# Turning a kernel's probabilities on VectorE in squares of 32, for the last three of five attention tiles

## The chip, the core and the metric

The kernel runs on one core of a Trainium2 chip. The metric is the device time of one execution, in microseconds (us), as the median of several runs. Names of engines: PE is TensorE's matrix multiplication, PEld its weight load, DVE is VectorE, ACT is ScalarE, POOL is GpSimd, SP is SyncE.

## What is computed

Sliding-window attention (4 batches, 8 heads, 576 positions, 64 values a head, window 64) is followed by two feed-forward parts. All is float32.

```
rel = pos[:, None] - pos[None, :]
mask = (rel >= 0) & (rel < window)                       # window = 64
scores = np.where(mask, scale * np.matmul(q, k.transpose(0, 1, 3, 2)), -1000000000.0)
attn = np.exp(scores - np.max(scores, axis=-1, keepdims=True))
attn = attn / (np.sum(attn, axis=-1, keepdims=True) + 1e-09)
x = np.matmul(attn, v)                                   # heads side by side: 2304 tokens x 512
h = np.maximum(np.maximum(x @ w1, x @ w2), x @ w3)       # 512 -> 768
x = h @ w_out                                            # 768 -> 512
h = x @ w_in                                             # 512 -> 2048
g = np.where(h >= 1, h, np.where(h <= -1, 0.0, (h + 1) ** 2 / 4))
out = g @ w_out2                                         # 2048 -> 512
```

## The kernel before

The 2304 tokens are cut into nine tiles of 256, and these into five attention tiles of 1, 2, 2, 2 and 2 (`PIECES`). In each attention tile a *pair* is two heads, so there are four pairs a tile, 20 in all (n = 0 to 19); a *step* is a pair in one piece of 256 tokens, 36 in all (s = 0 to 35). Pairs 8 to 19 are the last three attention tiles; their steps are 12 to 35, two to a pair.

A step goes through all engines. TensorE makes the scores of a pair (`score`, L514). VectorE adds the mask and takes the row maxima (`maxima`, L878), which writes the step's four blocks of 128 x 128 into one of four slots of `prob`. A row of such a block is a query; the rows are two blocks of 64 queries and the 128 columns are the keys of that block's window. ScalarE takes the exponents in place with their sums (`exponents`, L669) and adds a small constant (`safe_sum`, L678). VectorE takes the reciprocal (`invert`, L884), and GpSimd multiplies the step's 512 columns with it (`normalize`, L1053). In the kernel before, TensorE then turns the four blocks against an identity into the bank `p_in` (`probs`, L523), ScalarE copies this to one of four slots of `pT` (`p_copy`, L684), and TensorE multiplies with v (`values`, L538), which makes the pair's part of x, transposed, in the bank `o_ps`. ScalarE rounds this to a high part (`x_hi_of`) and VectorE makes the low part (`x_lo_of`, L865).

Beside the attention of one tile runs layer 1 (x by w1, w2, w3) of the tile before it: 18 groups a tile, 90 in all. A group is 4 x 3 products of 512 columns (256 in the first tile) into one of two accumulators, even groups the one and odd groups the other (`layer1`, L566). The first six groups of a tile are copied out by ScalarE (L694), the other twelve are compared with what stands there by VectorE (L898); either one frees the accumulator (`acc_free`) for the group two later. Groups 18 to 35 belong to the second tile, 36 to 53 to the third, 54 to 71 to the fourth; they run beside the attention of the third, fourth and fifth tile. Groups 72 to 89 have no attention beside them. The layers after that (L600, L627, L647) are not touched.

Each engine works through a queue of its own in order. What stands where is set ahead of time by a planner, `in_order`: for the beginning the order is written out by hand (`FIRST`); after that each kind of work gets a due time in units of groups (`place`, `spot`, with `SPREAD` for where a tile's pairs lie, `LEAD` for how many pairs ahead the scores are made, `LAG` for how far ahead of the values the turnings stand, and `AROUND` for each engine's offset), and the queue is sorted by it.

Of the kernel before, what the change touches and what calls it, by code (L numbers as in the profile page):

```python
# [49 lines left out]
SPAN = WINDOW + BLK  # L50
# [10 lines left out]
PAIRS = H // 2  # L61
# [4 lines left out]
STEP = [(a, u, part) for a in range(L1_TILES) for u in range(PAIRS) for part in range(PIECES[a])]  # L66
ALL_STEPS = len(STEP)
ALL_PAIRS = PAIRS * L1_TILES
PAIR_OF = [PAIRS * a + u for a, u, _ in STEP]
# [8 lines left out]
PROBS = 4  # L78

# [24 lines left out]
def steps_of(n):  # L108

    a, u = divmod(n, PAIRS)  # L110
    return step_at(a, u, 0), step_at(a, u + 1, 0)
# [37 lines left out]
LOADED_BY_ACT = "q0 mask0 q1"  # L149
GROUP = [0.53 if n == 1 else 1.0 for n in PIECES]  # L150
LAYER1_AT = [GROUPS * sum(GROUP[:t]) for t in range(L1_TILES)]
SPREAD = {1: (3.1, 0.92), 2: (3.84, 1.35), 3: (3.93, 2.3), 4: (0.41, 2.66)}
LEAD = {1: 2, 2: 1, 3: 2, 4: 2}
LAG = {1: (1.26, 0.62), 2: (2.06, 0.98), 3: (3.84, 1.26), 4: (2.9, 1.73)}
AROUND = {
    "SP": {"k": ("score", -5.0), "q": ("score", -5.05), "v": ("values", -5.0)},
    "PE": {"score": ("score", 0.01), "probs": ("probs", 0.0), "values": ("values", 0.0)},
    "ACT": {"exp": ("score", 0.4), "safe": ("score", 1.0), "p": ("probs", 0.2), "x_hi": ("values", 0.3)},
    "DVE": {"max": ("score", -0.2), "invert": ("score", 0.9), "x_lo": ("values", 0.5)},
    "POOL": {"norm": ("score", 1.0)},  # L160
}

STEP_APART = 0.8
OF_PAIRS = ("k", "q", "score", "values", "x_hi", "x_lo")
GROUP_AT = {"PE": 0.5, "ACT": 1.05, "DVE": 1.05}


def spot(n):

    a, u = divmod(n, PAIRS)  # L170
    if a == 0:
        return float(n - PAIRS)
    first, last = SPREAD[a]
    return LAYER1_AT[a - 1] + first + (GROUPS * GROUP[a - 1] - last - first) * u / (PAIRS - 1)


def place(kind, i, near):

    n, part = (i, 0) if kind in OF_PAIRS else (PAIR_OF[i], STEP[i][2])
    if near == "score":  # L180
        return spot(n - LEAD[n // PAIRS]) + STEP_APART * part
    return spot(n) - (LAG[n // PAIRS][part] if near == "probs" else 0)
# [3 lines left out]
    return [(word.rstrip("0123456789"), int(word[len(word.rstrip("0123456789")):])) for word in text.split()]  # L186


def in_order(engine):
    words = words_of(FIRST[engine])  # L190
    begun = set(words)
    later = []
    for kind, (near, around) in AROUND[engine].items():
        at = -math.inf

        for i in range(PAIRS, ALL_PAIRS if kind in OF_PAIRS else ALL_STEPS):
            at = max(at, place(kind, i, near) + around)
            if (kind, i) not in begun:
                later.append((at, kind, i))
    for gr in range(GROUPS * L1_TILES if engine in GROUP_AT else 0):  # L200
        if engine == "PE" and gr < EARLY:
            continue
        mine = {"PE": range(GROUPS), "ACT": range(C1), "DVE": range(C1, GROUPS)}[engine]
        if gr % GROUPS in mine and ("group", gr) not in begun:
            t = gr // GROUPS
            later.append((LAYER1_AT[t] + GROUP[t] * (gr % GROUPS + GROUP_AT[engine]), "group", gr))
    return words + [(kind, i) for _, kind, i in sorted(later)]
# [31 lines left out]
def attention_mlp_kernel(nc, q, k, v, w1, w2, w3, w_out, w34_dram, masks, out):  # L239
    ctx = ExitStack()  # L240

    def sem(name):
        return ctx.enter_context(nc.semaphore(name))
# [11 lines left out]
    xT, at = place("xT", [P, 2, 2, KC, MOST], F32R, X_AT)  # L255


    q2, at = place("q2", [P, BUFS, MOST], F32, at)
    k2, at = place("k2", [P, BUFS, KEYS], F32, at)
    v2, at = place("v2", [P, V_BUFS, NB, P], F32, at)  # L260
    prob, at = place("prob", [P, PROBS, NB, SPAN], F32, at)
    pT, at = place("pT", [P, PROBS, NB * P], F32, at)
    mask, at = place("mask", [P, 3, SPAN], F32, at)
    ident, at = place("ident", [P, P], F32, at)
    tiny, at = place("tiny", [P, 8], F32, at)
    neg_max, at = place("neg_max", [P, PROBS, NB], F32, at)
    row_sum, at = place("row_sum", [P, PROBS, NB], F32, at)
    safe, at = place("safe", [P, PROBS, NB], F32, at)
# [4 lines left out]
    wo1, at = place("wo1", [P, 2, C1, DM], F32R, A_AT)  # L273
    h1s, H1S_END = place("h1s", [P, 2, 2, C1, MTOK], F32R, at)
    RAW_AT = H1S_END + 4 * MTOK // 3
    stage, at = place("stage", [P, 3 * 2 * DM], F32, RAW_AT)
# [49 lines left out]
    scored, maxed, exped = sem("scored"), sem("maxed"), sem("exped")  # L326
    sum_safe, inverted, normed = sem("sum_safe"), sem("inverted"), sem("normed")
    p_turned, p_copied, valued = sem("p_turned"), sem("p_copied"), sem("valued")
    x_hi, x_lo = sem("x_hi"), sem("x_lo")
    l1_done = sem("l1_done")  # L330
    acc_free = [sem("acc_free0"), sem("acc_free1")]
# [20 lines left out]
    def after(eng, s, count):  # L352

        if not isinstance(count, int) or count > 0:
            eng.wait_ge(s, count)
# [18 lines left out]
    def half_of(i):  # L374

        return slice(i * D, (i + 1) * D)

    def x_side(a):

# [124 lines left out]
    def _(pe):  # L504
# [21 lines left out]
        def values(n):  # L526
            first, end = steps_of(n)
            for s in range(first, end):
                pe.wait_ge(v_in[s % V_BUFS], 16 * (s // V_BUFS + 1))
            pe.wait_ge(p_copied, end)  # L530
            after(pe, x_lo, n)
            for s in range(first, end):
                for b in range(NB):

                    for h in range(2):
                        to = ((s - first) * NB + b) * BLK
                        at = (b // 2 * 2 + h) * P + b % 2 * BLK
                        mm = pe.matmul(o_ps[half_of(h), to:to + BLK], v2[:, s % V_BUFS, b, half_of(h)],  # L538
                                       pT[:, s % PROBS, at:at + BLK], start=True, stop=True, skip_group_check=True)
            mm.then_inc(valued, 1)  # L540
# [110 lines left out]
        for g_at in range(PERIODS + 1):  # L651
            n = 0
# [209 lines left out]
    def _(dve):  # L862
# [4 lines left out]
        def maxima(s):  # L867
            if s == 0:
                dve.wait_ge(mask_in, 16)
            after(dve, p_turned, s - PROBS + 1)  # L870
            n, part = PAIR_OF[s], STEP[s][2]
            dve.wait_ge(scored, n + 1)
            for i in range(NB):
                x, h = divmod(i, 2)
                first = begins_at(s)
                of = 0 if first is None or first // 2 != x else 1 + first % 2
                at = part * TOK + x * SPAN
                dve.tensor_tensor_reduce(prob[:, s % PROBS, i, :], scores_in[n % 2][:, h, at:at + SPAN], mask[:, of, :],  # L878
                                         -SCALE, BIG, ALU.add, ALU.min, neg_max[:, s % PROBS, i:i + 1]).then_inc(maxed, 1)

        def invert(s):
            dve.wait_ge(sum_safe, s + 1)
            after(dve, normed, s - PROBS + 1)
            dve.reciprocal(row_inv[:, s % PROBS, :], safe[:, s % PROBS, :]).then_inc(inverted, 1)  # L884
# [17 lines left out]
        for kind, i in in_order("DVE"):  # L902
            if kind == "max":
                maxima(i)
            elif kind == "invert":
                invert(i)
            elif kind == "x_lo":
                x_lo_of(i)
            elif kind == "w_lo":
                weights_lo(*divmod(i, KC))  # L910
            elif kind == "group":
                layer1(*divmod(i, GROUPS))
# [277 lines left out]
```

## Time and profile before

| what | value |
|---|---|
| time, median of 3 runs | 745.41 us (745.23 to 747.02) |
| span of the profiled execution, first to last instruction | 743.4 us |
| TensorE busy | 736.2 us, 99% |
| VectorE busy | 302.1 us, 41% |
| ScalarE busy | 329.9 us, 44% |
| GpSimd busy | 309.0 us, 42% |
| granted TensorE clock | 1.000 |

The profiled execution's own time is known by its span alone; the median of the runs is 2.0 us longer. Busy times are sums over the whole span, in which different stretches have different limits, so the stretch of the attention has to be read by itself: the chain of work that ended last tells which engine's work follows on which, and the timeline of each engine when its instructions began. A matmul's duration overlaps with that of the next, so a run of matmuls is read from its first start to the next work's start, as the chain does.

### The profile page before, as it was taken

The numbers are of one execution on the slowest core, as the hardware profiler recorded it, in microseconds if no ns is written. First come the engines' busy times: TensorE is split into PE (matmuls) and PEld (weight loads), VectorE is DVE, ScalarE is ACT, GpSimd is POOL, SyncE is SP. The second block draws the span as 40 slices with busy tenths as digits, with TensorE's granted clock in tenths as the row PEclk, the third lists the DMA queues.
The fourth block names the chain that finished last, engine by engine and source line by source line (L and its number), as shares of the span: only waits on it lengthen the run. The fifth ranks groups of instructions, "written<-read, shape, count | busy, mean of one in ns | idle before, by whom it ended". The sixth has DMA issues, their size and how long they took to land.

```text
span 743.4 us, 12661 instructions
## 1 busy us (share of the span) xinstructions
PE 736.2 (99%) x4706; PEld 653.0 (88%) x4706; DVE 302.1 (41%) x746; ACT 329.9 (44%) x795; POOL 309.0 (42%) x237
## 2 busy tenths in 40 slices
PE   8999999999999999999999999999999999999998
PEld 6998888888888888999999889989899898999986
DVE  5642242243222024353147522645644453266334
ACT  6854444354520201454255543474554455245332
POOL 4631121111110520565068752676774376267321
PEclk9999999999999999999999999999999999999999
DMA  9842221221002100110011020011210004001302
GB/s 339 299 158 82 99 89 59 63 86 39 21 0 86 57 1 0 57 56 0 0 57 58 0 86 1 1 72 42 79 64 2 1 0 152 19 2 57 114 0 86
DMA packets 24040, 46.18 MB, mean 62 GB/s; under 512 B 2224, under 2 KB 3632, under 8 KB 23984
## 3 DMA queue, kind: packets, MB, share of 16 engines
q1 hardware_dynamic: 23552, 44.97, 17.7%
q8 instruction: 36, 0.59, 0.3%
q10 hardware_dynamic: 432, 0.46, 0.2%
q14 instruction: 20, 0.16, 0.1%
HBM read 37.55 MB, written 7.86 MB: 61 GB/s over the span
## 4 chain that ended last, share of the span: by engine, by line
PE 96%; ACT 2%; DVE 1%; DMA 1%; issue 0%; POOL 0%; ACTq 0%; DVEq 0%
PE wide L566 29%; PE wide L647 26%; PE bank L627 24%; PE wide L600 10%; PE bank L538 2%; PE wide L514 2%; PE bank L523 2%; ACT prob L669 1%; PE wide L551 1%; DMA q<-q_dram 1%; DVE part_in L994 0%; ACT pT L684 0%; DVE prob L878 0%; POOL prob L1053 0%; ACT safe L678 0%
## 5 line engine op out<-in xcount | busy, mean ns | idle before, releaser
L566 PE MATMUL wide<-xT,w 128*128 128x512 f32 (+1 forms) x1032 | 228.4, 377 | 0.0
L566 PEld LDWEIGHTS wide<-xT,w 128*128 128x128 f32 x1032 | 180.5, 188 | 34.3 <-issue 1.7
L647 PE MATMUL wide<-w4s,gT 128*128 128x512 f32 x864 | 205.6, 391 | 0.0
L647 PEld LDWEIGHTS wide<-w4s,gT 128*128 128x128 f32 x864 | 161.4, 188 | 32.1 <-POOL gT L1045 0.5
L1045 POOL TENSOR_TENSOR gT<-g,gT 128x384 fp32r<-128x384 f32 x96 | 111.3, 1169 | 175.4 <-ACT gT L664 175.4
L627 PE MATMUL bank<-yT,w3s 128*128 128x384 f32 x1008 | 183.5, 336 | 0.0
L627 PEld LDWEIGHTS bank<-yT,w3s 128*128 128x128 f32 x1008 | 177.1, 188 | 4.1 <-DVE g L986 0.3
L968 DVE TENSOR_TENSOR pu<-bank,pu 128x384 f32<-128x384 f32 x72 | 40.1, 557 | 174.9 <-PE bank L627 173.0
L1053 POOL TENSOR_TENSOR prob<-prob,row_inv 128x512 f32<-128x512 f32 x36 | 38.1, 1063 | 152.7 <-DVE row_inv L884 152.6
L791 ACT ACTIVATE g_sq<-g_sq,half 128x384 f32<-128x384 f32 x96 | 58.9, 616 | 85.4 <-DVE g_sq L980 83.4
L898 DVE TENSOR_TENSOR h<-wide,h 128x512 f32<-128x512 f32 (+1 forms) x60 | 38.1, 634 | 94.1 <-PE wide L566 93.9
L600 PE MATMUL wide<-h1s,wo 128*128 x432 | 75.1, 334 | 0.0
L600 PEld LDWEIGHTS wide<-h1s,wo 128*128 128x128 f32 x432 | 74.9, 188 | 0.1
L787 ACT ACTIVATE pu<-bank 128x384 f32<-128x384 f32 x72 | 34.5, 479 | 80.9 <-PE bank L627 80.8
L878 DVE CUSTOM_DVE_ANT_0 prob<-wide,mask 128x128 f32<-128x128 f32 x144 | 32.9, 285 | 72.1 <-PE wide L514 72.1
L669 ACT ACTIVATE prob<-prob,neg_max 128x128 f32<-128x128 f32 x144 | 55.9, 391 | 11.2 <-DVE neg_max L878 11.0
L986 DVE TENSOR_TENSOR g<-pu,g_sq 128x384 f32<-128x384 f32 x72 | 47.9, 666 | 21.6 <-ACT g_sq L791 21.6
L664 ACT ACTIVATE gT<-g 128x384 fp32r<-128x384 f32 x96 | 47.2, 516 | 14.8 <-DVE g L986 14.6
L684 ACT ACTIVATE pT<-bank 128x512 f32<-128x512 f32 x36 | 21.4, 595 | 65.2 <-PE bank L523 65.0
L1045 POOL TENSOR_TENSOR yT<-t_sums,yT 128x768 fp32r<-128x768 f32 x20 | 38.4, 1936 | 7.1 <-ACT yT L664 7.1
L694 ACT ACTIVATE h<-wide 128x512 f32<-128x512 f32 (+1 forms) x30 | 16.4, 552 | 38.2 <-PE wide L566 37.9
L980 DVE TENSOR_SCALAR g_sq<-pu 128x384 f32<-128x384 f32 x72 | 31.0, 432 | 2.4
(56 smaller groups left out, 538.6 us busy)
## 6 DMA issues: line engine op xcount, KB each, us to landing
v<-v_dram SPq DMA_DIRECT2D x36, 256.0 KB, 4.0
raw<-w_dram SPq DMA_DIRECT2D x16, 512.0 KB, 3.6
h<-moe_w_dram SPq DMA_DIRECT2D x12, 384.0 KB, 6.5
k<-k_dram SPq DMA_DIRECT2D x16, 288.0 KB, 5.1
q<-q_dram SPq DMA_DIRECT2D x16, 256.0 KB, 4.5
part_dram<-o_sb SPq DMA_DIRECT2D x12, 256.0 KB, 2.0
part_in<-part_dram SPq DMA_DIRECT2D x2, 1536.0 KB, 6.8
out_dram<-part_in SPq DMA_DIRECT2D x11, 256.0 KB, 2.0
```

The source lines that it names most:

```text
L566: mm = pe.matmul(acc[bank][:, cols], w123[:, wp, w, kc, c * P:(c + 1) * P], xT[:, x_side(t), xp, kc, 0:TOKENS[t]], start=(kc == x == 0), s ...
L600: mm = pe.matmul(acc[c % 2][:, 0:MTOK], wo1[:, wp, kc, c * P:(c + 1) * P], h1s[:, of(t, 1), hp, kc, :].rearrange("p a n -> p (a n)"), star ...
L627: mm = pe.matmul(bank[:, 0:MTOK], w3s[j % HALF_F][:, wp, W_OF[m], kc * P:(kc + 1) * P], yT[:, m, yp, kc, :], start=(m in (0, 1, 3) and kc ...
L647: mm = pe.matmul(acc4[b], gT[:, k, gp, tb * P:(tb + 1) * P], w4s[pair_f(g) % HALF_F][:, wp, f, :], start=(first and x == 0), stop=(last an ...
L664: return act.activation(dst, src, ACT.Copy)
L669: act.activation(prob[:, s % PROBS, b, :], prob[:, s % PROBS, b, :], ACT.Exp, bias=neg_max[:, s % PROBS, b:b + 1], scale=-1.0, accum_out=r ...
L791: act.activation(g_sq[:, k % 2, :], g_sq[:, k % 2, :], ACT.Square, bias=half[:, 0:1], scale=0.5).then_inc(squared, 1)
L898: dve.tensor_tensor(h, acc[gr % 2][:, 0:cols], h, ALU.max).then_inc(acc_free[gr % 2], 1)
L968: dve.tensor_tensor(pu[:, g_at % 2, at, :], (c, a, c)[n][:, 0:MTOK], pu[:, g_at % 2, at, :], ALU.add)\
L986: dve.tensor_tensor(g[:, G_AT[k], :], output(g_at, k), g_sq[:, k % 2, :], ALU.max).then_inc(g_done, 1)
L1045: return pool.tensor_tensor(dst, src, high.bitcast(F32), ALU.subtract)
L1053: pool.tensor_tensor(prob[:, s % PROBS, :, :], prob[:, s % PROBS, :, :], row_inv[:, s % PROBS, :].unsqueeze(2).to_broadcast([P, NB, SPAN]) ...
```

## The change

For pairs 8 to 19 (`BY_DVE = 2 * PAIRS`) TensorE's turnings (`probs`) and ScalarE's copies (`p_copy`) are gone. In their place VectorE turns squares of 32 x 32 from `prob` straight into `pT`: `turn(n, half)`, two halves a pair. A half takes two of the four groups of 32 query rows, and for each of them three of the four groups of 32 keys, those that the window can reach; one instruction does this for all eight blocks of the pair's two steps. The fourth group of keys is not written: `pT` keeps there what the earlier tiles left, which is zero. Each half waits until GpSimd has multiplied both steps of the pair (`normed`) and until the values of two pairs earlier have been read from the slot (`valued`). TensorE's values of such a pair wait for all 12 turnings (`p_placed`), and so does the score maximum that writes the slot of `prob` next. The planner places the halves 1.9 groups and 1.2 groups ahead of the pair's values, and the spread of the last tile's pairs is changed.

```diff
+BY_DVE = 2 * PAIRS
+BLOCK = 32
+TURNS = 6
-SPREAD = {1: (3.1, 0.92), 2: (3.84, 1.35), 3: (3.93, 2.3), 4: (0.41, 2.66)}
+SPREAD = {1: (3.1, 0.92), 2: (3.84, 1.35), 3: (3.93, 2.3), 4: (1.5, 2.0)}
-    "DVE": {"max": ("score", -0.2), "invert": ("score", 0.9), "x_lo": ("values", 0.5)},
+    "DVE": {"max": ("score", -0.2), "invert": ("score", 0.9), "turned": ("values", -1.9), "x_lo": ("values", 0.5)},
+TURN_APART = 0.7
...
+    if kind == "turned":
+        return spot(n) + TURN_APART * part
...
+    if kind == "turned":
+        return range(2 * BY_DVE, 2 * ALL_PAIRS)
+    if kind in ("probs", "p"):
+        return range(PAIRS, steps_of(BY_DVE)[0])
...
+    def placed_by(n):
+
+        return 2 * TURNS * (n - BY_DVE + 1)
...
-            pe.wait_ge(p_copied, end)
+            if n < BY_DVE:
+                pe.wait_ge(p_copied, end)
+            else:
+                pe.wait_ge(p_placed, placed_by(n))
...
-            after(dve, p_turned, s - PROBS + 1)
             n, part = PAIR_OF[s], STEP[s][2]
+            if s - PROBS < steps_of(BY_DVE)[0]:
+                after(dve, p_turned, s - PROBS + 1)
+            else:
+                dve.wait_ge(p_placed, placed_by(PAIR_OF[s - PROBS]))
...
+        def turn(n, half):
+
+            first, end = steps_of(n)
+            dve.wait_ge(normed, end)
+            dve.wait_ge(valued, n - 1)
+            at = first % PROBS
+            of = prob[:, at:at + end - first, :, :].rearrange("p s i k -> p (s i) k")
+            to = pT[:, at:at + end - first, :].rearrange("p s (i k) -> p (s i) k", k=SPAN)
+            for i in (2 * half, 2 * half + 1):
+                rows = slice(i * BLOCK, (i + 1) * BLOCK)
+                for j in range(i % 2, i % 2 + 3):
+                    keys = slice(j * BLOCK, (j + 1) * BLOCK)
+                    dve.transpose(to[keys, :, rows], of[rows, :, keys]).then_inc(p_placed, 1)
```

The planner's rules, worked through with the new numbers, give these queues around the turnings (turned 2n and 2n+1 are the halves of pair n; max and invert carry the number of the step, x_lo that of the pair, group that of the layer-1 group). On TensorE, where the turnings are gone, each pair's stretch is: score, four groups, values, except that five groups stand there for pairs 11, 12, 18 and 19, and that before the values of pair 8 the groups are 16 and 17 of 256 columns and then 18 to 21.

```
VectorE, pairs 8 to 10:   invert12 group17 invert13 turned16 turned17 max14 x_lo8 max15 invert14 invert15 turned18 turned19 group24
                          max16 group25 x_lo9 max17 invert16 group26 invert17 group27 turned20 group28 turned21 group29
VectorE, pairs 11 to 13:  max18 x_lo10 max19 max20 max21 group30 invert18 group31 invert19 invert20 invert21 turned22 group32 turned23
                          group33 max22 group34 x_lo11 max23 invert22 group35 invert23 turned24 turned25 max24 x_lo12 max25 invert24
                          invert25 turned26 turned27 group42
VectorE, pairs 14 and 17: max26 group43 x_lo13 max27 invert26 group44 invert27 turned28 group45 turned29 group46
                          ... max32 x_lo16 max33 invert32 invert33 turned34 turned35
VectorE, pairs 18 and 19: max34 x_lo17 max35 group60 invert34 invert35 group61 group62 turned36 turned37 group63 group64 x_lo18
                          group65 group66 group67 turned38 turned39 group68 group69 x_lo19
```

Pairs 15 and 16 stand as pair 14 does.

## Rows read from the trace of the kernel before

**Rows 1.** The page's busy times: us busy, share of the span, instructions.
```profile
PE 736.2 (99%) x4706; PEld 653.0 (88%) x4706; DVE 302.1 (41%) x746; ACT 329.9 (44%) x795; POOL 309.0 (42%) x237
```
**Rows 2.** The page's chain that ended last, shares of the span by line.
```profile
PE wide L566 29%; PE wide L647 26%; PE bank L627 24%; PE wide L600 10%; PE bank L538 2%; PE wide L514 2%; PE bank L523 2%; ACT prob L669 1%; PE wide L551 1%; DMA q<-q_dram 1%; DVE part_in L994 0%; ACT pT L684 0%; DVE prob L878 0%; POOL prob L1053 0%; ACT safe L678 0%
```
**Rows 3.** The chain in order of time, pair 10: start us, us, what.
```profile
85.11 5.68 PE wide L566 x24
90.79 0.44 PE bank L523 x4
91.23 2.77 PE wide L566 x12
94.00 0.44 PE bank L523 x4
94.44 2.75 PE wide L566 x12
97.19 1.08 PE bank L538 x32
```
**Rows 4.** Busy time by stretch, the sum of 53.7 to 233.7 us.
```profile
sum 180.00, PE 180.00 PEld 148.05 DVE 55.26 ACT 74.78 POOL 24.89; mean PE 60.00 PEld 49.35 DVE 18.42 ACT 24.93 POOL 8.30
```
**Rows 5.** Lines L523 and L684, 62 to 234 us: count, duration ns min/median/max.
```profile
L523 PE MATMUL bank<-ident,prob x96: 270/272/328, 62.2 to 229.6; 128*128 128x128 f32 x96
L684 ACT ACTIVATE pT<-bank x24: 576/598/601, 62.9 to 229.9; 128x512 f32<-128x512 f32 x24
```
**Rows 6.** The chain in order of time: two unbroken runs of layer 1.
```profile
100.18 8.39 PE wide L566 x36
...
233.71 57.35 PE wide L566 x252
```
**Rows 7.** Timeline of VectorE, 292 us: start us, us, what (three of four sums).
```profile
292.04 0.42 DVE L926 TENSOR_TENSOR s_sums<-raw 128x256 f32<-128x256 f32 x1
292.37 0.42 DVE L928 TENSOR_TENSOR s_sums<-s_sums,raw 128x256 f32<-128x256 f32 x1
292.83 0.42 DVE L930 TENSOR_TENSOR s_sums<-raw,s_sums 128x256 f32<-128x256 f32 x1
```
**Rows 8.** VectorE's groups, 60 to 234 us: busy us, mean ns, idle before.
```profile
L898 DVE TENSOR_TENSOR h<-wide,h 128x512 f32<-128x512 f32 x33 | 22.6, 686 | 43.2 <-PE wide L566 43.1
```
**Rows 9.** Timeline of GpSimd, the products of the probabilities.
```profile
58.94 1.04 POOL L1053 TENSOR_TENSOR prob<-prob,row_inv 128x512 f32<-128x512 f32 x1 [0.47 <-DVE row_inv L884]
...
75.92 1.04 POOL L1053 TENSOR_TENSOR prob<-prob,row_inv 128x512 f32<-128x512 f32 x1 [1.17 <-DVE row_inv L884]
...
89.94 1.04 POOL L1053 TENSOR_TENSOR prob<-prob,row_inv 128x512 f32<-128x512 f32 x1 [0.47 <-DVE row_inv L884]
...
106.91 3.04 POOL L1053 TENSOR_TENSOR prob<-prob,row_inv 128x512 f32<-128x512 f32 x3 [1.55 <-DVE row_inv L884]
```
**Rows 10.** The chain in order of time: what follows four score blocks (start = T).
```profile
53.74 8.66 PE wide L566 x48
...
70.92 5.67 PE wide L566 x24
...
117.09 2.96 PE wide L566 x12
...
134.00 0.59 PE bank L523 x4
```
**Rows 11.** Timeline of VectorE: reciprocals of second steps, and one layer-1 maximum.
```profile
89.68 0.18 DVE L884 RECIPROCAL row_inv<-safe 128x4 f32<-128x4 f32 x1 [0.75 <-ACT safe L678]
90.83 0.69 DVE L898 TENSOR_TENSOR h<-wide,h 128x512 f32<-128x512 f32 x1 [0.97 <-PE wide L566]
...
121.99 0.18 DVE L884 RECIPROCAL row_inv<-safe 128x4 f32<-128x4 f32 x1 [1.08 <-ACT safe L678]
...
139.95 0.18 DVE L884 RECIPROCAL row_inv<-safe 128x4 f32<-128x4 f32 x1 [2.17 <-ACT safe L678]
```
**Rows 12.** Timeline of VectorE: the low part of the last pair's output.
```profile
234.39 0.69 DVE L865 TENSOR_TENSOR xT<-bank,xT 128x512 fp32r<-128x512 f32 x1 [1.03 <-ACT xT L664]
```

More of the change, by code:

```diff
@@ L177, in place @@
 def place(kind, i, near):
-    n, part = (i, 0) if kind in OF_PAIRS else (PAIR_OF[i], STEP[i][2])
+    n, part = (i, 0) if kind in OF_PAIRS else divmod(i, 2) if kind == "turned" else (PAIR_OF[i], STEP[i][2])
+    if kind == "turned":
+        return spot(n) + TURN_APART * part
     if near == "score":
@@ L186, in words_of, with indices @@
     return [(word.rstrip("0123456789"), int(word[len(word.rstrip("0123456789")):])) for word in text.split()]
+def indices(kind):
+    if kind == "turned":
+        return range(2 * BY_DVE, 2 * ALL_PAIRS)
+    if kind in ("probs", "p"):
+        return range(PAIRS, steps_of(BY_DVE)[0])
+    return range(PAIRS, ALL_PAIRS if kind in OF_PAIRS else ALL_STEPS)
 def in_order(engine):
@@ L194, in in_order @@
         at = -math.inf
-        for i in range(PAIRS, ALL_PAIRS if kind in OF_PAIRS else ALL_STEPS):
+        for i in indices(kind):
             at = max(at, place(kind, i, near) + around)
@@ L328, in attention_mlp_kernel @@
     p_turned, p_copied, valued = sem("p_turned"), sem("p_copied"), sem("valued")
+    p_placed = sem("p_placed")
     x_hi, x_lo = sem("x_hi"), sem("x_lo")
@@ L906, in _ @@
                 invert(i)
+            elif kind == "turned":
+                turn(*divmod(i, 2))
             elif kind == "x_lo":
```

## Prediction

> **What bounds the kernel now.** I read the busy times first: TensorE is busy for 99% of the span [rows 1]. That alone doesn't bound the kernel, so the chain of work that ended last comes second: 96% of it lies on TensorE, and 2% of the span on L523, the turnings of the probabilities [rows 2]. Third, the chain in order of time. One pair's stretch in the third tile, from the end of one score block to the end of the next values block, reads: layer-1 groups, four turnings (0.44 us), a group, four turnings (0.44 us), a group, the values (1.08 us), each beginning where the one before ends [rows 3]. So in this stretch nothing but TensorE's own work sets the pace, and what is taken from it comes off the end, as long as nothing that it then waits for is late. In the stretch that the change touches, from 53.7 to 233.7 us, VectorE is busy for 55.3 us of 180 and TensorE for all of it [rows 4]: there is room on VectorE in sum. The question is whether the room lies where it is wanted.
>
> **What is removed.** BY_DVE is pair 8, so the three tiles of pairs 8 to 19 change, with 24 steps: 96 turnings and 24 copies are in that stretch [rows 5]. On the chain one step's four turnings take 0.44 us [rows 3], so 24 x 0.44 = 10.5 us. Layer 1 is also broken up less often. Of one pair the 48 layer-1 matmuls take 5.68 + 2.77 + 2.75 = 11.20 us with two turnings among them [rows 3]; in a long run 12 take 57.35 / 21 = 2.73 us, so 48 take 10.92. An unbroken run after a score block pays a start of 8.39 - 3 x 2.73 = 0.20 [rows 6]. What is left, 0.08 us for each of 12 pairs, is 1 us that may go too. The saving on TensorE lies between 10.5 and 11.5 us; I take 11.0. ScalarE loses 24 copies of 0.60 us [rows 5], 14.3 us that are off the path; this makes some exponents earlier by one copy.
>
> **What is added.** For each pair VectorE does two halves of six turnings, each of 32 partitions and 8 x 32 = 256 elements in a partition: 12 for a pair, 144 in all. No such instruction is in the trace of before. The nearest rows are VectorE's four sums of 256 float32 elements, SBUF to SBUF, of which the last three stand here: each lasts 0.42 us; the second and third, which need nothing of each other, begin 0.33 us apart; the fourth, which waits for the third, begins 0.46 us after it [rows 7]. So between one turning and the next lie 0.33 to 0.46 us, if a turning streams as a sum does. I take 0.42, one after the other without overlap, since each turning writes another set of 32 partitions than the one before it, unlike anything in this trace. A pair then costs 5.04 us, and all 144 cost 60 us: VectorE would be busy for some 115 of 170 us. A bound above this pair of rows is a turning that must fill a square before it can empty it: 512 columns' worth, and 512 columns last 0.69 us [rows 8]. A price below zero is excluded: VectorE gives up no work for these.
>
> The Trainium skill (VectorE: DVE Perf Modes, section "Two Vector instructions with no wait between them") says that an instruction whose output starts in another group of 32 partitions than the last one's is held until all earlier ones have finished; by that the 0.33 us of the independent sums would not be reached, and no run here shows it yet. The same page (section "The three transpose paths") gives 311 ns for a VectorE turning of 128x128 in 16 bits; adding 128 columns at the slope between [rows 7] and [rows 8] makes an estimate of 0.44 us, and the time would be 737.5.
>
> **Where the turnings stand.** VectorE works its queue in order, so each half delays what stands behind it, and each waits at its head for GpSimd's products of the whole pair (normed). Behind a half stand maxima of layer-1 groups, which free TensorE's two accumulators: group g's must be done when group g+2 begins. And TensorE's values now wait for the second half, at the head of its own queue, with all of layer 1 behind them. The other new wait, of a score maximum for the turning of the pair two before it (its slot of prob), is met by the order on VectorE itself, and that for pT by values two pairs earlier. So I go through the pairs with the planner's order. T is the end of the last score block before the values; d is the time from one turning to the next. A group is 2.73 us and the first pays 0.2: values with four groups before them are due at T + 11.1, with five at T + 13.85, and the third group ends at T + 8.4 [rows 6].
> - Pair 8: its products were done at 59.98, T + 6.24, and values are due only after 8.66 + 2 x 2.75 = 14.2 us [rows 9, 10]. Ready at 6.24 + 12d = 11.3. No cost.
> - Pair 9: products at 76.96, T + 6.04 [rows 9, 10]; both halves next to each other, ready at 6.04 + 12d = 11.08, due 11.1. Just met.
> - Pair 10: one group's maximum stands ahead of the first half (done at 91.52, T + 6.41) [rows 3, 11] and another one (0.69 us) between the halves. Ready at 6.41 + 0.69 + 12d = 12.14: 1.04 us late.
> - Pair 11: the products come late, since four steps' scores are made in a row: 107.92 (a third of the way through the block of three), T + 7.74 [rows 6, 9]. The first half ends at 10.26; the maximum behind it, 0.69 us, frees its accumulator at 10.95, wanted at 11.1; the second half ends at 13.5, due 13.85. Just met.
> - Pair 12: products done a pair earlier; after the second reciprocal, which ended at 122.17, T + 5.1 [rows 10, 11], ready at 10, due 13.85. No cost.
> - Pairs 13 and 17: both halves follow the second reciprocal, in before at 140.13, T + 6.13 [rows 10, 11], and earlier by one copy on ScalarE, 5.5. Ready at 10.6, due 11.1.
> - Pairs 14, 15, 16: first half after the reciprocal at T + 4.75 (the row at 89.68, after 85.11) [rows 3, 11], then a maximum: done at 7.96, wanted at 8.4; second half at 10.5, due 11.1.
> - Pairs 18 and 19: both halves stand behind the maximum of the third group: 8.4 + 0.69 + 12d = 14.1, due 13.85: 0.28 us late each.
> The late ones make 1.04 + 2 x 0.28 = 1.6 us. Passing on an event takes some 0.08 us (a reciprocal ends at 89.86, GpSimd begins at 89.94) [rows 9, 11], and on five paths that are late or just met this makes 0.4. Waits: 2.0 us.
>
> **What moves.** The last tile's pairs are spread otherwise (SPREAD[4]): values 16 to 19 come after groups 55, 59, 64 and 69 instead of 53, 58, 63 and 68. No instruction is added by this. The last one leaves two groups, 5.5 us, in front of group 72, which needs its output; in before the low part of that output was done at 235.08, 1.4 us after the values [rows 6, 12], and now a maximum or two stand before it. I cost it at nothing; if that cover went it would be the 1.4 us. The DMA queues keep their order.
>
> **Sum.** The profile's span is 743.4 us and the median of the runs 745.41, so 2.0 us lie around the span and I carry them over. 745.4 - 11.0 + 2.0 = **736.4 us**.
>
> **The rivals.**
> A. *Turnings overlap as the independent sums do*, d = 0.33 [rows 7]: pair 10 is then ready at 11.06 and nobody is late. 745.4 - 11.0 = 734.4, 733.9 with the whole 11.5. For it speaks that every row of VectorE in this trace that waits for nothing overlaps; against it that all of those use the same partitions.
> B. *Each turning begins only when the former's event is there*, d = 0.46 [rows 7], or VectorE is otherwise dearer: pair 9 is late by 0.46, pair 10 by 1.52, pair 11 by 0.1, pairs 18 and 19 by 0.77 each, with events 4.0: 738.4. With d = 0.50 it would be 8 us of waits, 742.4.
> C. *VectorE becomes the bound, and the kernel is slower.* From about d = 0.48 on nearly every pair is late, and each further 0.01 us costs 12 x 0.01 in each. At 0.53 the waits are 1.3 (pair 9), 2.4 (10), 1.0 (11), 0.8 (13 and 17 each), 0.7 (14 to 16 each) and 1.6 (18 and 19 each), 11.4 us: the saving is gone. At 0.69, a square filled and emptied in turn [rows 8], they are 0.3, 3.2, 4.3, 2.9, 2.7 twice, 2.6 three times and 3.5 twice, some 31 us: 745.4 - 11 + 31 = 765. The place would be TensorE's wait ahead of the values. For it speaks only that no turning is in the trace; against it that every streaming row of VectorE here takes one element at a time, 0.27 us for 256 more [rows 7, 8].
> D. *The removed work wasn't on the path*, so that something else takes up the 11 us: 745.4. The chain speaks against it: the turnings stand in it with nothing beside them [rows 3], and after the attention the same chain is TensorE alone for 57 us [rows 6].
>
> **How the numbers follow.** About 0.3% is what a measurement of this kernel can tell from no change: 743.2 to 747.6. Chances: the forecast 0.40 (735 to 737.8); A 0.15; B up to d = 0.50 0.25 (to 742.5); between this and the slow case 0.07, about half of it within 0.3% and half faster; C 0.09; D 0.04. Faster: 0.40 + 0.15 + 0.25 + 0.03 = 0.83; same 0.04 + 0.04 = 0.08; slower 0.09. From 733.7 (A with the whole saving, and a little) to 742.5 (d = 0.50) lie 0.80.
>
> **What would show it.** In the profile after: 48 matmuls with L523 instead of 144, and 12 copies of pT instead of 36; 144 turnings on VectorE with a spacing of 0.33 to 0.46 us, which decides between the forecast, A, B and C; TensorE's idle time ahead of the values, with a turning as releaser, at pairs 10, 18 and 19 (about 1.0, 0.3 and 0.3 us) and hardly elsewhere; TensorE's stretch from one pair to the next shorter by about 0.9 us where no wait shows. Wrong would be: idle time at every pair (a dearer turning), idle time ahead of layer-1 groups with a maximum as releaser (a half too long in front of it), or groups longer than 2.73 us.

## The result, and the profile after

The changed kernel takes 741.46 us (median of 4 runs, 741.24 to 741.60); the kernel before, run beside it, 746.21 (745.23 to 747.06). The ratio is 0.9942, 95% interval 0.9929 to 0.9954: faster by 0.6%, some 4.3 us, where 9.0 were forecast. The profiled execution took 741.42 us with a span of 739.6, 3.8 us less than the span before.

The page after: its busy times and its chain that ended last, by line:

```profile
PE 726.6 (98%) x4610; PEld 643.5 (87%) x4610; DVE 367.2 (50%) x890; ACT 317.5 (43%) x771; POOL 309.8 (42%) x237
PE wide L672 26%; PE bank L652 24%; PE wide L591 23%; PE wide L625 10%; DVE pT L921 4%; PE bank L563 3%; ACT prob L694 2%; PE wide L536 2%; PE bank L545 1%; POOL prob L1097 1%; DVE part_in L1038 0%; PE wide L598 0%; DVE prob L906 0%; ACT safe L703 0%; DVE h L940 0%
```

and VectorE's new group, the turnings (us busy, mean ns of one, us idle ahead of it):

```profile
L921 DVE STREAM_TRANSPOSE pT<-prob 32x256 f32<-32x256 f32 x144 | 62.7, 435 | 7.0 <-POOL prob L1097 2.8
```

Against [rows 1] TensorE has 9.6 us less to do and VectorE some 65 more. Against [rows 2] there is a new member of the chain: 4% of the span now lies on VectorE's turnings (L921). TensorE waits for them. Its timeline shows where (the bracket is its idle time ahead of the row, and who ended it; L563 are the values, L591 is layer 1):

```profile
67.77 1.15 PE L563 MATMUL bank<-pT,v 128*64 128x64 f32 x32
...
81.86 1.15 PE L563 MATMUL bank<-pT,v 128*64 128x64 f32 x32 [0.80 <-DVE pT L921]
...
96.91 1.15 PE L563 MATMUL bank<-pT,v 128*64 128x64 f32 x32 [1.75 <-DVE pT L921]
...
111.32 3.01 PE L591 MATMUL wide<-xT,w 128*128 128x512 f32 x12 [0.22 <-DVE h L940]
...
143.86 1.15 PE L563 MATMUL bank<-pT,v 128*64 128x64 f32 x32 [0.29 <-DVE pT L921]
...
214.38 1.15 PE L563 MATMUL bank<-pT,v 128*64 128x64 f32 x32 [1.06 <-DVE pT L921]
...
230.44 1.15 PE L563 MATMUL bank<-pT,v 128*64 128x64 f32 x32 [1.06 <-DVE pT L921]
```

These are pairs 8 (no wait), 9, 10, 11 (a maximum that frees an accumulator), 13, 18 and 19: the places that the prediction named as late or just met, and 13. Their sum is 5.2 us. The chain in order of time shows how pair 9's wait is made (start us, us, what):

```profile
80.22 0.44 DVE pT L921
80.66 0.03 issue
80.69 0.44 DVE pT L921
81.13 0.03 issue
81.16 0.45 DVE pT L921
81.62 0.25 issue
81.86 1.15 PE bank L563 x32
```

One turning begins 0.47 us after the other: its 0.435 us and 0.03 on top. From the end of the last one to the first value 0.25 us pass. That is not the passing of one event alone: ahead of the values, behind the wait for the turnings (L555), TensorE's queue holds one more wait, long met, for the low part of x (L373). The trace has both as instructions of its sequencer (PEldq), and the weight load of the first value follows them. For pair 9 (start to the nearest 0.1 us):

```profile
L555 PEldq EVENT_SEMAPHORE  x1: 51/51/51, 81.6 to 81.6; - x1
L373 PEldq EVENT_SEMAPHORE  x1: 51/51/51, 81.8 to 81.8; - x1
```

The first of them begins 0.04 us after the last turning's end, in each of the five late pairs; the rest of the 0.25 to 0.29 us is TensorE's own way through the second wait and the load. Where a layer-1 group waits for a maximum alone (111.32, pair 11), 0.05 us lie between the two.

One measure serves for all kernels below. In different executions the beginning of the program, which no experiment touches, ends up to 2 us apart: pair 8's layer-1 run, which follows its score block, begins at 53.74 us in the profiles of before and after and at 53.76 to 55.70 in the others (with 1.03 us taken off in e4 and e8, see there), and the chain differs already in the first load of q (4.72 us in the profile of before, 5.31 in one of the others). So each profile is cut at the start of that run (t8) and at the first product of L600, now L625 (t2). Each ratio comes from the runs of before made beside that kernel (medians 746.21 us for the changed kernel, 745.54 for e1 to e4, 746.63 for e5 to e8), so it is not the quotient of two times in this table:

| kernel | time, us | ratio to before (95%) | t8 to t2 | t2 to the end |
|---|---|---|---|---|
| before | 745.41 | | 237.32 | 452.34 |
| changed | 741.46 | 0.9942 (0.9929 to 0.9954) | 232.50 | 453.36 |
| e1_no_turning | 734.96 | 0.9854 (0.9838 to 0.9871) | 226.03 | 452.43 |
| e2_same_quadrant | 737.47 | 0.9888 (0.9872 to 0.9905) | 226.77 | 453.35 |
| e3_last_earlier | 739.42 | 0.9913 (0.9896 to 0.9929) | 230.24 | 453.42 |
| e4_all_earlier | 735.23 | 0.9857 (0.9841 to 0.9874) | 226.28 (see there) | 453.36 |
| e5_old_spread | 749.75 | 1.0037 (1.0023 to 1.0051) | 239.34 | 453.40 |
| e6_split_turnings | 749.07 | 1.0033 (1.0022 to 1.0044) | 241.10 | 452.35 |
| e7_spread_alone | 745.55 | 0.9991 (0.9979 to 1.0002) | 237.39 | 452.44 |
| e8_all_earlier_pad | 735.12 | 0.9845 (0.9827 to 0.9863) | 226.27 (see there) | 452.33 |

### The profile page after: what moved, and what is told of

It reads as the page before. It is cut to its first block, busy times and chain, and to the rows that moved or that the text cites. A ratio compares the mean times of both kernels' runs of the same rounds, so it can differ in the third digit from the quotient of the medians.

```text
span 739.6 us, 12565 instructions
## 1 busy us (share of the span) xinstructions
PE 726.6 (98%) x4610; PEld 643.5 (87%) x4610; DVE 367.2 (50%) x890; ACT 317.5 (43%) x771; POOL 309.8 (42%) x237
## 4 chain that ended last, share of the span: by engine, by line
PE 89%; DVE 5%; ACT 3%; issue 2%; POOL 1%; DVEq 0%; POOLq 0%; ACTq 0%
PE wide L672 26%; PE bank L652 24%; PE wide L591 23%; PE wide L625 10%; DVE pT L921 4%; PE bank L563 3%; ACT prob L694 2%; PE wide L536 2%; PE bank L545 1%; POOL prob L1097 1%; DVE part_in L1038 0%; PE wide L598 0%; DVE prob L906 0%; ACT safe L703 0%; DVE h L940 0%
## 5 line engine op out<-in xcount | busy, mean ns | idle before, releaser
L591 PE MATMUL wide<-xT,w 128*128 128x512 f32 (+1 forms) x1032 | 223.3, 375 | 0.2 <-DVE h L940 0.2
L591 PEld LDWEIGHTS wide<-xT,w 128*128 128x128 f32 x1032 | 181.7, 188 | 36.8 <-issue 2.2
L625 PE MATMUL wide<-h1s,wo 128*128 x432 | 75.1, 335 | 0.0
L625 PEld LDWEIGHTS wide<-h1s,wo 128*128 128x128 f32 x432 | 74.9, 188 | 0.1
L921 DVE STREAM_TRANSPOSE pT<-prob 32x256 f32<-32x256 f32 x144 | 62.7, 435 | 7.0 <-POOL prob L1097 2.8
L689 ACT ACTIVATE xT<-bank 128x512 fp32r<-128x512 f32 (+1 forms) x20 | 11.0, 552 | 83.4 <-PE bank L563 83.4
```

Source lines behind the costliest of these rows:

```text
L591: mm = pe.matmul(acc[bank][:, cols], w123[:, wp, w, kc, c * P:(c + 1) * P], xT[:, x_side(t), xp, kc, 0:TOKENS[t]], start=(kc == x == 0), s ...
L625: mm = pe.matmul(acc[c % 2][:, 0:MTOK], wo1[:, wp, kc, c * P:(c + 1) * P], h1s[:, of(t, 1), hp, kc, :].rearrange("p a n -> p (a n)"), star ...
L689: return act.activation(dst, src, ACT.Copy)
L921: dve.transpose(to[keys, :, rows], of[rows, :, keys]).then_inc(p_placed, 1)
```

## The experiments

The theory (S) was that the turnings taken from TensorE were worth the 11 us of the forecast, and that half of it was given back in waits for VectorE, because a turning is dearer than I took and several pairs have no room. The rivals: that the removal itself is worth only some 5 us (R1); that the price is a turning's own, whatever its partitions (F, against H: held because the partitions change); that the order doesn't matter, since VectorE has too much to do in sum; and that the gain is the spread's.

### e1: no turning at all

```diff
-                pe.wait_ge(p_placed, placed_by(n))
+                pe.wait_ge(normed, end)
...
-                dve.wait_ge(p_placed, placed_by(PAIR_OF[s - PROBS]))
+                dve.wait_ge(normed, s - PROBS + 1)
...
-                turn(*divmod(i, 2))
+                pass
```

> The changed kernel without any turning of pairs 8 to 19: VectorE's 144 turnings are left out, values wait for GpSimd's products instead (pT holds old numbers, so attention of these pairs isn't computed rightly). It measures what TensorE gains at most. Theory S (the removed turnings are worth 10.6 to 11 us, and 5.2 us of waits for VectorE with 0.7 us of restarts behind them take half of it back): no idle TensorE ahead of values, the end of layer 1 (first product of L625) at about 280.3 us instead of 286.2 in the changed kernel, time 734.5 to 735.5. Rival R1 (the turnings were partly hidden, so that their removal is worth only some 5 us): end of layer 1 at 285 to 286, time 740 to 741.5. Rival R2 (0.9 us more are lost in the layers after 540 us by the changed phase of the engines, whatever VectorE does in the attention): a wait of TensorE of 0.5 us or more between 530 and 560 us here too.

Measured: 734.96 us; from t8 to t2 226.03 us, 11.29 less than before. TensorE waits for nobody in this stretch; the rows of pairs 9 and 10:

```profile
81.59 1.15 PE L563 MATMUL bank<-pT,v 128*64 128x64 f32 x32
...
94.82 1.15 PE L563 MATMUL bank<-pT,v 128*64 128x64 f32 x32
```

R1 falls: TensorE's 96 turnings are worth 11.3 us, at the upper end of the 10.5 to 11.5 of the prediction. R2, the wait behind 540 us, isn't in this profile; more of it at e8. The kernel also gives each pair's lateness in the changed one, waits and slower restarts together: the distance from one pair's values to the next, there less here. Pair 9: 14.09 - 13.22 = 0.87 us; 10: 15.05 - 13.23 = 1.82; 11: 0.60; 12: -0.01; 13: 0.37; 14, 15 and 16: 0.16, 0.16, 0.18; 17: 0.01; 18: 1.13; 19: 1.16. The sum is 6.45 us, and the stretches differ by 232.50 - 226.03 = 6.47.

### e2: the same turnings, four in a row on the same partitions

```diff
-            for i in (2 * half, 2 * half + 1):
-                rows = slice(i * BLOCK, (i + 1) * BLOCK)
-                for j in range(i % 2, i % 2 + 3):
-                    keys = slice(j * BLOCK, (j + 1) * BLOCK)
-                    dve.transpose(to[keys, :, rows], of[rows, :, keys]).then_inc(p_placed, 1)
+            for m in range(TURNS * half, TURNS * half + TURNS):
+                cols = slice(m % 4 * BLOCK, (m % 4 + 1) * BLOCK)
+                at_out = slice(m // 4 * BLOCK, (m // 4 + 1) * BLOCK)
+                dve.transpose(to[at_out, :, cols], of[0:BLOCK, :, cols]).then_inc(p_placed, 1)
```

> The changed kernel with the same number and size of turnings, but all read partitions 0 to 31, and four in a row write the same 32 partitions (the probabilities of other partitions aren't turned, so attention of pairs 8 to 19 isn't computed rightly). Theory H (a turning starts only when the former has ended because the set of 32 partitions changes): 0.33 to 0.35 us between turnings of the same four, 0.467 where the set changes (3 of 12 in a pair), 4.5 us a pair instead of 5.6; waits of values about 0.7 us at pair 10 and hardly elsewhere; time 736 to 737. Rival F (0.467 is the turning's own price, whatever its partitions): 0.467 everywhere, time 741.0 to 741.8.

Measured: 737.47 us, and in the profile t8 to t2 226.77. The chain at pair 10 (the last column counts the turnings that are merged in a row):

```profile
89.74 1.40 DVE pT L920 x4
91.14 0.03 issue
91.17 0.71 DVE pT L920 x2
91.89 0.08 issue
91.97 0.69 DVE h L939
92.66 0.03 issue
92.69 0.76 DVE pT L920 x2
93.45 0.03 issue
93.48 1.43 DVE pT L920 x4
94.91 0.25 issue
95.15 0.86 PE bank L563 x22
```

Four turnings on the same partitions take 1.43 us, so they begin (1.43 - 0.43) / 3 = 0.33 us apart, as the independent sums of [rows 7]. Where the group of 32 partitions that is written changes (91.14, 93.45) the next one begins 0.03 us after the former has ended. H holds, F falls. The Trainium skill (VectorE: DVE Perf Modes, section "Two Vector instructions with no wait between them") states this rule, and the trace agrees: 0.47 us where the group of 32 partitions changes, 0.33 where it doesn't. In the changed kernel each of the 12 turnings of a pair changes it. The prediction's other reason for a spacing of 0.46 us, that each turning waits for the former's event (B), falls too: every turning here raises its event as in the changed kernel. Only pair 10 is late here, by 0.62 us (0.7 was expected). The profiled execution took 735.94 us, the three others 737.4 to 737.7: the median is 0.5 above the 736 to 737 that were expected. No profile shows where the three were longer.

### e3: the last two pairs' turnings earlier

```diff
+EARLIER = {18: (-0.75, 0.3), 19: (-0.75, 0.3)}
...
-        return spot(n) + TURN_APART * part
+        return spot(n) + EARLIER.get(n, (0.0, TURN_APART))[part]
```

> The changed kernel with the turnings of pairs 18 and 19 placed earlier on VectorE: the first half ahead of the third group's maximum instead of behind it, the second half behind it. Theory S: these two pairs' waits, 1.06 us each with 0.07 of slower restart, go; the others stay (0.8, 1.75, 0.22, 0.29); time 739.0 to 739.4. Rival (the turnings are late because VectorE has too much work in sum, so that a different order only moves the wait): 741 to 741.8, with waits of layer-1 groups 62 to 68 for maxima in place of those of the values.

Measured: 739.42 us, 2.0 less than the changed kernel, and 2.26 less from t8 to t2. All waits of TensorE for VectorE that are left:

```profile
82.27 1.15 PE L564 MATMUL bank<-pT,v 128*64 128x64 f32 x32 [0.80 <-DVE pT L922]
...
97.31 1.15 PE L564 MATMUL bank<-pT,v 128*64 128x64 f32 x32 [1.75 <-DVE pT L922]
...
111.72 3.01 PE L592 MATMUL wide<-xT,w 128*128 128x512 f32 x12 [0.23 <-DVE h L941]
...
144.31 1.15 PE L564 MATMUL bank<-pT,v 128*64 128x64 f32 x32 [0.29 <-DVE pT L922]
```

Pairs 18 and 19 are gone from the list and nothing has come in their place. VectorE was not short of time in sum; the half stood behind a maximum that it did not need.

### e4: all turnings earlier

The turnings of pairs 9, 10 and 13 to 19 move, and the third tile's scores are made one pair earlier.

```diff
-LEAD = {1: 2, 2: 1, 3: 2, 4: 2}
+LEAD = {1: 2, 2: 2, 3: 2, 4: 2}
...
+EARLIER = {9: (-1.65, -1.25), 10: (-1.1, 0.0), 13: (-0.8, 0.0), 14: (-0.62, 0.7), 15: (-0.54, 0.7), 16: (-0.39, 0.7),
+           17: (-1.67, -0.97), 18: (-0.75, 0.3), 19: (-0.75, 0.3)}
...
-        return spot(n) + TURN_APART * part
+        return spot(n) + EARLIER.get(n, (0.0, TURN_APART))[part]
```

> The changed kernel with the same turnings, but placed earlier for pairs 9, 10 and 13 to 19, in front of maxima and reciprocals for which they stood behind, and with scores of the third tile made two pairs ahead (LEAD of tile 2 from 1 to 2), so that products are there earlier. Theory S: no waits of values over 0.2 us left, and the time within 1 us of the kernel without turnings, 734.8 to 736. Rival R1 or a VectorE that is too slow in sum (57% busy in this stretch): 739 or more.

Measured: 735.23 us, 0.27 from the kernel without turnings, and 1.4% below the kernel before. Its t8 lies behind pair 9's score block as well, 1.03 us later, which the table adds back: 226.28, 0.25 above e1. The values of pairs 9 and 10 have no wait:

```profile
82.11 1.15 PE L565 MATMUL bank<-pT,v 128*64 128x64 f32 x32
...
95.34 1.15 PE L565 MATMUL bank<-pT,v 128*64 128x64 f32 x32
```

and the page's busy times show VectorE with nearly the same 366 us as in the changed kernel:

```profile
PE 725.7 (99%) x4610; PEld 643.3 (88%) x4610; DVE 365.7 (50%) x890; ACT 317.7 (43%) x771; POOL 310.0 (42%) x237
```

In the stretch of the attention, 53.7 to 230.5 us, TensorE is never idle and VectorE is busy for 66%, not for the 57% of the expectation:

```profile
sum 176.80, PE 176.80 PEld 144.95 DVE 116.13 ACT 60.28 POOL 23.92; mean PE 176.80 PEld 144.95 DVE 116.13 ACT 60.28 POOL 23.92
```

The turnings cost what they cost in the changed kernel, 0.435 us each; what is gone is their lateness. This version beats both kernels. How much of the gain comes from the earlier scores and how much from the order on VectorE is not shown.

### e5: the old spread of the last tile

```diff
-SPREAD = {1: (3.1, 0.92), 2: (3.84, 1.35), 3: (3.93, 2.3), 4: (1.5, 2.0)}
+SPREAD = {1: (3.1, 0.92), 2: (3.84, 1.35), 3: (3.93, 2.3), 4: (0.41, 2.66)}
```

> The changed kernel with the spread of the last tile's pairs as in the kernel before (SPREAD[4] back to 0.41, 2.66). By the lateness sums with 0.467 us a turning and 0.25 us from the last turning to the values: pair 16 then has only two groups ahead of its values, so its second half is some 3.8 us late, pairs 18 and 19 some 1.8 us each; the other waits stay (0.8, 1.75, 0.22, 0.29). Theory S: about 5.4 us slower than the changed kernel, 746 to 748, no better than before. Rival (the spread is beside the point, and what was moved costs or brings nothing): 741 to 742.

Measured: 749.75 us, slower than before by 0.4%, and slower than expected. From t8 to t2 it is 6.8 us above the changed kernel; TensorE's waits for VectorE make 10.6 us instead of 5.2, the 5.4 more that were expected. The rest goes with TensorE's granted clock. Behind the longest wait, in which TensorE stood still for 4.04 us, the clock stands at 0.50, the lower of its two levels (1.2 GHz), and then at 1.00 again:

```profile
180.40:184.30 3.90, 0.00 (x0) 0.00 (x0) 3.65 (x11) 0.00 (x0) 1.04 (x1) 1.00 0.00 0
184.90:188.20 3.30, 3.30 (x54) 2.85 (x50) 0.21 (x1) 0.60 (x1) 0.48 (x1) 0.50 0.32 83
188.30:191.60 3.30, 3.30 (x16) 2.72 (x15) 2.07 (x15) 2.23 (x10) 0.00 (x0) 1.00 0.33 81
```

(A row holds the window, its length, the busy times of PE, PEld, DVE, ACT and POOL, the granted clock, and the DMA.) The next pair's values come 17.46 us after those of pair 16, where the same five groups take 15.96 at pair 12: 1.5 us. Another 1.7 us of the difference to the changed kernel is the beginning of the program (t8 at 55.46 in this profile). Pairs 16 and 18 (19 waits as long as 18):

```profile
184.34 1.56 PE L563 MATMUL bank<-pT,v 128*64 128x64 f32 x32 [4.04 <-DVE pT L921]
...
219.57 1.15 PE L563 MATMUL bank<-pT,v 128*64 128x64 f32 x32 [1.75 <-DVE pT L921]
```

The sums by order had 3.8 and 1.8. The new spread is needed: with the old one pair 16 has two groups ahead of its values, 5.7 us, and its turnings are ready 4.0 us after that; the whole gain is lost.

### e6: every turning cut in two

```diff
-TURNS = 6
+TURNS = 12
...
-                    dve.transpose(to[keys, :, rows], of[rows, :, keys]).then_inc(p_placed, 1)
+                    for x in (slice(0, NB), slice(NB, 2 * NB)):
+                        dve.transpose(to[keys, x, rows], of[rows, x, keys]).then_inc(p_placed, 1)
```

> The changed kernel with every turning cut in two of 128 elements, one for each step: 24 a pair, the two of a couple on the same partitions. Theory H (held only where the set of partitions changes): second of a couple 0.20 us after the first, next couple 0.335 after that, 0.535 us a couple, 6.4 us a pair; by the lateness sums waits of 1.6 us at pair 9, 2.65 at 10, 1.2 at 11, about 1.0 at each of 13 to 17, 1.9 at 18 and 19, some 14 us: 750 to 752, slower than before. Rival F (each turning pays its whole duration): 0.335 between all, 8 us a pair, 765 or more.

Measured: 749.07 us, slower than before by 0.3%. The chain at pair 9 has couples of 0.49 us and a step of 0.03 between them, 0.52 a couple where H expected 0.535 and F 0.67:

```profile
76.25 0.49 DVE pT L922 x2
76.74 0.03 issue
76.78 0.49 DVE pT L922 x2
77.27 0.03 issue
```

One of 128 elements lasts 0.281 us on average, so the second of a couple begins about 0.21 us after the first. TensorE's waits for VectorE between t8 and t2 add up to 11.4 us, less than the 14 that were expected, and the kernel takes 15.1 us more than e1 there. Between the two lie restarts, and a stretch of half clock here too: behind pair 10's wait of 2.46 us the granted clock is 0.50 from 98.7 to 102.0 us; half of these 3.3 us, some 1.7, is the most that it can have cost. In all, some 0.7 us more for a pair turn 4.8 us of gain into 3.8 of loss. This is the prediction's rival C on the chip, by another way. Its point of no gain lies between 0.467 (changed) and 0.52 us (here); a straight line between the two gives an estimate of 0.50, where the prediction had 0.53.

### e7: the spread alone

```diff
-SPREAD = {1: (3.1, 0.92), 2: (3.84, 1.35), 3: (3.93, 2.3), 4: (0.41, 2.66)}
+SPREAD = {1: (3.1, 0.92), 2: (3.84, 1.35), 3: (3.93, 2.3), 4: (1.5, 2.0)}
```

This is the kernel before with the line changed.

> The kernel before with only the new spread of the last tile's pairs (SPREAD[4] = 1.5, 2.0), turnings on TensorE. Both theories: no gain of its own, within 0.3% of before, 744.5 to 747.5. If it is over 1 us faster, a part of the change's gain is the spread's and not the turnings'.

Measured: 745.55 us, ratio 0.9991 (0.9979 to 1.0002); 237.39 us from t8 to t2, 237.32 before. Alone it is worth nothing.

### e8: e4 with 24 idle instructions on VectorE

```diff
+    spare, at = place("spare", [P, 64], F32, at)
...
+        for i in range(24):
+            dve.memset(spare[:, i:i + 1], 0.0)
         weight_sums(0)
```

> The kernel with all turnings placed earlier, and 24 tiny instructions (writes of one element to a tile that nobody reads) put on VectorE between the last maximum of layer 1 and the first weight sums, about 280 us. In all kernels with 144 turnings VectorE begins one instruction 0.4 us late, 254 us after the first product of L625, while an instruction packet lands, and TensorE then loses 0.9 us in the next 15 us. Theory I (the place where the next packet of VectorE's instructions is fetched falls into a tight spot): with 24 instructions more that place moves, the wait of 0.55 us near 549 us goes or moves elsewhere. If it goes: 734.2 to 734.6 instead of 735.2. Rival (something else in the phase of the engines): the same wait 254 us after that product, 735.0 to 736.0.

From t2 on the changed kernel does nothing new, yet takes 453.36 us where before took 452.34. The two traces run alike, to within 0.12 us on VectorE, up to 254 us behind t2. Then VectorE begins a clamp 0.36 us later, with nothing named ahead of it but VectorE's own work. Six us on, its four weight sums fall on GpSimd's work, where in before three of them fall into a gap of it (1.05 us, ahead of 552.96). VectorE and GpSimd after, then the same of before (two sums of four):

```profile
540.77 0.56 DVE L1024 TENSOR_SCALAR g_sq<-bank 128x384 f32<-128x384 f32 x1 [0.48 <-DVE g L1030]
...
546.75 1.51 DVE L969 TENSOR_TENSOR s_sums<-raw 128x256 f32<-128x256 f32 x1
548.18 1.23 DVE L970 TENSOR_TENSOR s_sums<-raw 128x256 f32<-128x256 f32 x1
...
544.98 2.99 POOL L1089 TENSOR_TENSOR w4s<-raw,w4s 128x512 fp32r<-128x512 f32 x2
547.94 1.19 POOL L1089 TENSOR_TENSOR gT<-g,gT 128x384 fp32r<-128x384 f32 x1
```

```profile
545.23 0.56 DVE L980 TENSOR_SCALAR g_sq<-bank 128x384 f32<-128x384 f32 x1
...
552.25 0.41 DVE L925 TENSOR_TENSOR s_sums<-raw 128x256 f32<-128x256 f32 x1
552.58 0.41 DVE L926 TENSOR_TENSOR s_sums<-raw 128x256 f32<-128x256 f32 x1
...
552.96 1.24 POOL L1045 TENSOR_TENSOR gT<-g,gT 128x384 fp32r<-128x384 f32 x1 [1.05 <-ACT gT L664]
```

Three of the four sums, 0.41 us each in before, take 1.2 to 1.5 beside GpSimd's sums of the same kind, and TensorE stands still for 0.6 us, up to 556.2 us. How these 0.6 us follow from the sums, and the rest of the 1.0 us, is not shown. The Trainium skill (SBUF — State Buffer, section "SBUF: two separate sides") says that a VectorE instruction with two inputs in SBUF and a GpSimd instruction that reads SBUF shut each other out; these rows agree.

With the 24 instructions the first three sums of e8 last 0.41 us again and the fourth 1.12, as in before, there is no wait of TensorE behind t2, and the time from t2 is 452.33. Over ten profiles there are two values and nothing between: 453.35 to 453.42 in the five kernels with 144 turnings and nothing added, 452.33 to 452.44 in the five with 0, 288, or 144 and the 24. So the loss goes with the number of instructions ahead on VectorE's queue. That it is the place where a packet of instructions is fetched fits all ten profiles. In the five with the loss a packet of instructions on queue q14 lands at 255.2 to 255.8 us behind t2; the other five have none between 250 and 258 us, and in e8, with the 24 instructions, it stands at 239.9 to 240.3. But in the five the clamp begins 0.7 to 0.9 us before that packet's transfer (at 254.53 in the changed kernel), so it didn't wait for its landing, and no run varied the fetching itself: the cause stays open. The expected 734.2 to 734.6 was met by two of the four runs (734.24, 734.46); the other two, 735.78 and 736.16, make the median 735.12, and the one with the profile began late (t8 at 56.73 us, one score block later as in e4).

## Why the prediction was right or wrong, point by point

**TensorE's saving: right.** 11.0 us were forecast from the chain, 11.29 measured (e1).

**The price of a turning: the step that failed.** I took 0.42 us from [rows 7], between 0.33 and 0.46. It is 0.467, above that whole range: the instruction lasts 0.435, and the next one begins 0.03 behind its end. The reason that I gave for the upper part of the range, the change of partitions, was right (e2); the size was not, and 12 times 0.047 is 0.56 us for every pair that has no room. Put into the prediction's own sums, 0.467 alone makes the waits 4.0 us instead of 1.6, without the events: 2.4 of the 4.5 us that the waits came out larger. The next point is the other part of the failed step. The estimate of 0.44 from the Trainium skill's figure (VectorE: DVE Perf Modes, section "The three transpose paths") agrees with the measured duration, 0.435; I had not added the step between two of them.

**Passing on the event: undersized.** From the last turning to the first value it is 0.25 us, where I had taken the 0.08 between VectorE and GpSimd [rows 9, 11]; I had not counted the second wait and the weight load that stand there in TensorE's queue. The values, started from a standstill, take 0.07 us more. I had 0.4 us for all; with five to six late pairs it is some 1.7.

**Where the waits fall: right in place, wrong in size.** Forecast were pairs 10, 18 and 19 late, 9 and 11 just met. With 12d = 5.60 and 0.25 for the event the same sums give 0.8 (9), 1.85 (10), 0.13 for the accumulator at 11, 0.25 (13), 0.19 (14 to 16, which were forecast with 0.6 us to spare) and 1.1 (18 and 19). Measured were waits of 0.80, 1.75, 0.22, 0.29, 1.06 and 1.06, and at 14 to 16 a lateness of 0.16 to 0.18. Pair 17, which the prediction put beside 13, was not late (0.01). The rest up to 6.5 us are restarts. One sign that the prediction had named for being wrong is among these: the wait ahead of a layer-1 group with a maximum as releaser, at pair 11. As named, 48 turnings on TensorE and 12 copies are left, and pair 12, which has no wait, is shorter by 0.97 us (16.91 to 15.94); the spacing and the number of late pairs are not as named. So 2.0 us of waits became 6.5: 4.5 of the 5.2 us of span that were missing.

**What lies behind: missed.** I let the layers after the attention shift as a block. They lost 1.0 us (e8). With 11.3 - 6.5 - 1.0 = 3.8 us the difference of the two spans is accounted for.

**The moved spread: right as a cost of its own** (e7, nothing), but I did not say that the gain hangs on it (e5).

**The rivals.** B came nearest, by its spacing and not by its first mechanism: the turnings are held by the change of partitions and not by the former's event (e2). Its 738.4 us, for 0.46 us, had the event at 0.08 and the later layers untouched. A would need the same partitions (e2). C's mechanism is on the chip (e6), its point at an estimated 0.50 instead of 0.53. D falls with e1. The measured time lies inside the range, near its upper end; the forecast gain was more than double the real one.

## What to carry to other kernels

When work is moved from the bounding engine to an idle one, what counts is not that engine's busy share (half of the span here, 66% of the attention's stretch) but how late each piece is against its own deadline in an in-order queue. Twelve short instructions multiply an error of 0.05 us into 0.6 at every place without slack. Go through the places one by one, then move the pieces forward: with the same instructions, an earlier place, and one tile's scores a pair earlier, gave all but 0.3 us of the bound back (e4). Measure the bound first with a kernel that leaves the new work out (e1); it separates a small saving from a saving that is given back.

## What the runs showed of the hardware that was not expected

- VectorE's turning of 32 x 256 float32 elements lasts 0.435 us; successors that write the same 32 partitions begin 0.33 us apart, others 0.467 (e2).
- Right behind TensorE's standstill of 4.04 us in e5 and that of 2.46 us in e6 the granted clock was 0.50 (184.9 to 188.2 us and 98.7 to 102.0 us), and then 1.00 again.
- From VectorE's last turning to TensorE's first value 0.25 to 0.29 us pass. Only 0.04 of it lie ahead of the first wait in TensorE's queue; a second wait and a weight load follow. Where TensorE waits for one maximum alone it is 0.05, and from VectorE to GpSimd 0.08.
- With 144 instructions more on VectorE's queue 1.0 us was lost some 250 us later, in code that isn't changed; 24 idle ones took it away again (e8). Why is not shown.
